# Attention's steps in hand-written slot tables, with the sums for late down operands moved later

**Profile.** The page is one execution under the profiler, slowest core; times in us unless marked ns, Lnnn a source line. Parts: engine busy times, 40 slices in busy tenths (PEclk is TensorE's granted clock), DMA queues, the critical chain, the costliest instruction groups (busy, mean ns, idle before and its releaser), DMA issues.

```text
span 1681.5 us, 26389 instructions
## 1 busy us (share of the span) xinstructions
PE 1601.1 (95%) x10582; PEld 1583.9 (94%) x10582; DVE 1049.7 (62%) x1201; ACT 904.7 (54%) x1156; POOL 237.5 (14%) x294
## 2 busy tenths in 40 slices
PE   7999998888899889899999999999999999999998
PEld 6999897888899879899999999999999999999998
DVE  6787785565574664664765855756747656537454
ACT  4675654634545535547545557455466455474442
POOL 5310120121120221211201101102012010000000
PEclk9999999999999999999999999999999999999999
DMA  5899898887989878898888998888888888988886
GB/s 194 309 347 359 342 372 335 291 261 262 299 304 337 288 255 275 267 355 273 281 262 262 311 304 264 274 269 270 309 295 277 264 262 260 336 267 270 265 266 219
DMA packets 138008, 483.82 MB, mean 288 GB/s; under 512 B 14752, under 2 KB 14752, under 8 KB 135840
## 3 DMA queue, kind: packets, MB, share of 16 engines
q1 hardware_dynamic: 134080, 472.70, 83.0%
q10 hardware_dynamic: 3808, 9.44, 1.4%
HBM read 405.67 MB, written 76.41 MB: 287 GB/s over the span
## 4 chain that ended last, share of the span: by engine, by line
PE 73%; DVE 10%; DMA 9%; ACT 4%; issue 3%; SPq 0%; DVEq 0%; ACTq 0%
PE a_ps L806 19%; PE a_ps L784 18%; PE b_ps L806 14%; PE b_ps L784 13%; DMA xa_dram<-probs 5%; PE a_ps L710 2%; DMA w_raw<-weights 2%; PE t_ps L664 2%; PE t_ps L677 2%; DMA ring<-w_dram 2%; DVE w_sum L1200 1%; DVE gq L1269 1%; PE t_ps L650 1%; DVE sp_lo L1285 1%; DVE probs L1147 1%
## 5 line engine op out<-in xcount | busy, mean ns | idle before, releaser
L784 PE MATMUL a_ps<-xc_hi,ring 128*128 128x360 f32 (+1 forms) x1536 | 390.1, 323 | 16.4 <-DVE gq L1244 8.3
L806 PE MATMUL a_ps<-sp_hi,ring 128*128 128x360 f32 (+1 forms) x1536 | 375.0, 323 | 5.3 <-DMA ring<-w_dram 5.3
L784 PE MATMUL b_ps<-xc_hi,ring 128*128 128x360 f32 (+1 forms) x1152 | 290.6, 318 | 4.2 <-DMA ring<-w_dram 1.8
L784 PEld LDWEIGHTS a_ps<-xc_hi,ring 128*128 128x128 f32 x1536 | 272.3, 191 | 19.4 <-DVE gq L1244 10.4
L806 PEld LDWEIGHTS a_ps<-sp_hi,ring 128*128 128x128 f32 x1536 | 273.1, 194 | 5.8 <-issue 5.7
L1285 DVE TENSOR_TENSOR sp_lo<-gq,sp_hi 128x1440 fp32r<-128x1440 f32 (+3 forms) x156 | 197.2, 1283 | 122.6 <-ACT sp_hi L979 122.4
L806 PE MATMUL b_ps<-sp_hi,ring 128*128 128x360 f32 (+1 forms) x1152 | 273.4, 316 | 0.0
L806 PE MATMUL a_ps<-sp_lo,ring 128*128 128x360 f32 (+1 forms) x768 | 247.3, 322 | 0.0
L784 PE MATMUL a_ps<-xc_lo,ring 128*128 128x360 f32 (+1 forms) x768 | 244.8, 319 | 0.0
L784 PEld LDWEIGHTS b_ps<-xc_hi,ring 128*128 128x128 f32 x1152 | 201.6, 188 | 6.2 <-ACT gq L1001 3.3
L806 PEld LDWEIGHTS b_ps<-sp_hi,ring 128*128 128x128 f32 x1152 | 198.6, 188 | 0.0
(11 more groups left out here) (168 smaller groups left out, 2508.6 us busy)
## 6 DMA issues: line engine op xcount, KB each, us to landing
ring<-w_dram SPq DMA_DIRECT2D x672, 512.0 KB, 4.5
w_dram<-w_stage SPq DMA_DIRECT2D x32, 1024.0 KB, 5.8
w_dram<-ring SPq DMA_DIRECT2D x48, 512.0 KB, 5.5
w_raw<-weights SPq DMA_DIRECT2D x16, 1024.0 KB, 6.2
k_stage<-kT SPq DMA_DIRECT2D x30, 288.0 KB, 5.4
q_sb<-qT SPq DMA_DIRECT2D x30, 288.0 KB, 5.7
v_stage<-vP SPq DMA_DIRECT2D x30, 288.0 KB
xa_dram<-probs SPq DMA_DIRECT2D x28, 288.0 KB, 5.3
```

The costliest lines, as they stand in the source:

```text
L784: last = nc.tensor.matmul(bank[:, half, 0:th], w, xc_of(x, th)[:, j, k, :], start=(first and k == 0 and i == 0), stop=(k == 1 and i == 2), ...
L806: last = nc.tensor.matmul(bank[:, m, 0:th], w, split_of(g, th, turn, 2 * c + half), start=(first and half == 0 and i == 0), stop=(end and ...
```

**Timings so far.**

- time, median of 3 runs: 1679.96 us (1674.05 to 1682.8)
- the profiled execution: 1683.26 us; its span 1681.5 us
- TensorE matmul busy: 1601.1 us (95%)
- VectorE busy: 1049.7 us (62%)
- ScalarE busy: 904.7 us (54%)
- GpSimd busy: 237.5 us (14%)
- TensorE busy in 200 to 300, 300 to 400, 400 to 500, 500 to 600, 600 to 700 us: 90.87, 84.15, 91.01, 91.86, 88.10 us
- TensorE busy in 800 to 900, 1000 to 1100, 1200 to 1300 us: 100.00, 99.22, 100.00 us
- mean granted clock of TensorE: 0.985

**Reference program.**

```python
def _attn_ref(q, k, v):            # q, k, v: 8 x 8 x 576 x 64
    k_p = k.reshape(B, H, Sp, pool, D).mean(axis=3)
    v_p = v.reshape(B, H, Sp, pool, D).mean(axis=3)
    scores = scale * np.matmul(q, k_p.transpose(0, 1, 3, 2))
    scores = scores - np.max(scores, axis=-1, keepdims=True)
    attn = np.exp(scores)
    attn = attn / (np.sum(attn, axis=-1, keepdims=True) + 1e-09)
    return np.matmul(attn, v_p)

def _moe_ref(x, w_in, w_out, s, b):   # x: 4608 x 512, w_in: 512 x 2048
    r = np.maximum(x @ w_in, 0.0)
    return (s * (r * r) + b) @ w_out

def _moe2_ref(x, w_in, w_out):
    h = x @ w_in
    return (h * (1.0 / (1.0 + np.exp(-h)))) @ w_out

x = _moe2_ref(_moe_ref(tokens(_attn_ref(q, k, v))))
```

**Modification.** Each pair's steps get a tuple of slots of its own, in which several steps can share a slot. The lookup gives a list of steps, and every engine does them in that order. In the down half, four `combine` calls (the sums for products 4 and 6) move from down slots 3, 5, 7 and 9 to 7, 9, 13 and 17. Three of the slots at which a unit's second layer prepares the next unit's input move later, and that input's load is issued two slots later and also waits for one of the moved sums.

```diff
+LATE_COMBOS = {7: (4, 0), 9: (4, 1), 13: (6, 0), 17: (6, 1)}
-XR_SLOTS = (15, 17, 19, 21, 23, 25, 27)
+XR_SLOTS = (17, 19, 20, 22, 23, 25, 27)
...
 TURN_NAMES = ("scores", "sub", "exp", "sum", "norm", "turn0", "lo0", "turn1", "lo1", "values0", "add0", "values1", "add1")
-SPACED = (0, 1, 2, 3, 4, 6, 7, 9, 10, 12, 13, 15, 16)
-OVER_EDGE = (0, 1, 2, 3, 4, 6, 7, 8, 9, 11, 12, 14, 15)
-TIGHT = (0, 1, 2, 3, 4, 6, 7, 8, 9, 11, 12, 13, 14)
-FIRST_TURNS = ((0, SPACED), (17, SPACED), (66, SPACED), (83, SPACED))
-SIX = tuple((2 + 15 * n, TIGHT) for n in range(6))
-FOUR = ((0, SPACED), (17, OVER_EDGE), (SLOTS, TIGHT), (SLOTS + 15, TIGHT))
+FIRST_TURNS = (
+    (0, 1, 1, 5, 5, 6, 7, 9, 10, 12, 12, 15, 16),
+    (17, 21, 21, 21, 23, 25, 27, 29, 30, 35, 35, 36, 37),
+    (66, 69, 70, 70, 72, 74, 74, 76, 77, 78, 78, 82, 82),
+    (83, 86, 86, 86, 87, 90, 90, 92, 92, 97, 98, 99, 99),
+)
+SIX = (
+    (1, 2, 4, 7, 8, 8, 10, 11, 11, 13, 13, 15, 15),
+    (17, 19, 19, 21, 21, 23, 24, 25, 26, 28, 28, 31, 31),
+    (34, 34, 34, 34, 34, 39, 39, 42, 43, 44, 45, 46, 46),
+    (47, 48, 49, 49, 51, 54, 54, 59, 60, 61, 62, 62, 62),
+    (64, 65, 65, 66, 68, 70, 71, 71, 71, 73, 75, 77, 77),
+    (79, 80, 80, 83, 83, 85, 85, 87, 87, 89, 90, 91, 91),
+)
+FOUR = (
+    (0, 3, 3, 4, 4, 6, 7, 9, 10, 12, 13, 15, 16),
+    (17, 19, 19, 23, 23, 23, 24, 26, 26, 28, 33, 35, 36),
+    (55, 57, 58, 60, 60, 62, 64, 65, 66, 68, 69, 70, 70),
+    (72, 73, 74, 77, 78, 78, 78, 81, 83, 85, 88, 89, 90),
+)
 UNIT_TURNS = (FIRST_TURNS, SIX, SIX, FOUR, FOUR, FOUR)
...
-    for s, slots in enumerate(UNIT_TURNS, -1):
-        for base, offsets in slots:
-            for i, name in zip(offsets, TURN_NAMES):
-                assert (s, base + i) not in table
-                table[s, base + i] = (name, t)
+    for s, pairs in enumerate(UNIT_TURNS, -1):
+        for slots in pairs:
+            for slot, name in zip(slots, TURN_NAMES):
+                table.setdefault((s, slot), []).append((name, t))
...
-def turn_at(s, slot):
-    return TURNS.get((s, slot), (None, None))
+def turns_at(s, slot):
+    return TURNS.get((s, slot), [])
...
                 if s:
                     sp.wait_ge(dlo_ready, (2 * s - 1) * SPLITS + PIECE_END[7])
+                    sp.wait_ge(combined, (2 * s - 1) * len(COMBOS) + COMBOS.index((4, 1, 0)) + 1)
...
-                    if layer and slot == SLOTS_UP + RING + 10 and s + 1 < UNITS:
+                        for turn in turns_at(*divmod(done, 2 * SLOTS)):
+                            attention(*turn)
+                    if layer and slot == SLOTS_UP + RING + 12 and s + 1 < UNITS:
                         load_x(s + 1)
...
-                if d in (3, 5):
-                    combine(ph, 4, idx - 1)
-                elif d in (7, 9):
-                    combine(ph, 6, idx - 3)
+                if d in LATE_COMBOS:
+                    combine(ph, *LATE_COMBOS[d])
```

More of the change, by code:

```diff
@@ L545, in _ @@
                     store_sum(q, i // 2 - 2)
-                attention(*turn_at(-1, slot))
+                for turn in turns_at(-1, slot):
+                    attention(*turn)
                 if slot == FSLOTS - 28:
@@ L553, in _ @@
                     if done >= 0:
-                        attention(*turn_at(*divmod(done, 2 * SLOTS)))
-                    if layer and slot == SLOTS_UP + RING + 10 and s + 1 < UNITS:
+                        for turn in turns_at(*divmod(done, 2 * SLOTS)):
+                            attention(*turn)
+                    if layer and slot == SLOTS_UP + RING + 12 and s + 1 < UNITS:
                         load_x(s + 1)
@@ L623, in _ @@
             for slot in range(FSLOTS):
-                attention(*turn_at(-1, slot))
+                for turn in turns_at(-1, slot):
+                    attention(*turn)
             for slot in range(PHASES * SLOTS):
-                attention(*turn_at(*divmod(slot, 2 * SLOTS)))
+                for turn in turns_at(*divmod(slot, 2 * SLOTS)):
+                    attention(*turn)
         @block.tensor
@@ L630, in attention @@
             def attention(turn, t):
-                if turn is None:
-                    return
                 buf = buffers(t)
@@ L831, in _ @@
                 for slot in range(SLOTS):
-                    attention(*turn_at(ph // 2, ph % 2 * SLOTS + slot))
+                    for turn in turns_at(ph // 2, ph % 2 * SLOTS + slot):
+                        attention(*turn)
                     if slot < SLOTS_UP:
```

**Effect.** The edit saved 2.7% of the run time.

The changed kernel takes 1635.82 us (median of 4 runs, 1632.91 to 1636.79) where the kernel before takes 1681.38 us beside it: a ratio of 0.973, 95% interval 0.969 to 0.977, or 46 us less. The forecast was 1650 us.

The account below looks back on a forecast made before the run. TensorE was taken to bound the kernel. Expected savings of 19 us from three waits, 5 us of other idle, 3 us from the clock and 3 us from the opening make 30 us off 1680: 1650 us, range 1628 to 1673.

Parts of the forecast that it names:

- units 0 and 1 hold the gain: Units 0 and 1, densest attention: five stretches from 200 to 700 us leave TensorE 54 us idle, the main room for gain.
- 3 us from the opening: Opening: its own attention pairs were expected to give 3 us.
- left at nothing: Later units: hardly anything to win, as TensorE has 1.2 us of idle in 900 to 1000 us.
- TensorE waits for VectorE's attention steps and two thirds of 28.6 us would go: Units 0 and 1: TensorE's waits for low parts, normed probabilities and summed values, 28.6 us, shrink by 19 us.
- the wait for the summed values: Units 0 and 1: TensorE's wait for VectorE's summed values, 6.8 us of the 28.6 us expected to shrink by two thirds.
- another 5 us of idle time would go: Units 0 and 1: a fifth of TensorE's other 25 us of idle goes, 5 us.
- the clock gives 3 us back: TensorE's granted clock dips less in the denser stream, giving some 3 us back.
- VectorE's standing still for the store: Units 0 and 1: VectorE waits 25.3 us for the previous pair's output store, which holds the next subtraction's buffer.
- VectorE's wait for ScalarE's high parts: Units 0 and 1: VectorE is late partly because it waits 40.7 us for ScalarE's high parts.
- the run from scores to norm pays in a slot without forming work: Attention pairs: the blocking run moves into slots with no forming work, as slot 34; no size of its own.
- the four sums moved out of the head of the down half: Crowded start of each down half: the prediction given names only two subtractions taken out, with no size for the sums.
- The feared other side: Packed steps hold VectorE through forming: 24 pairs cost TensorE 1 us each, giving 1692 us; slower by over 0.5%: chance 0.06.

**Why the prediction was right in direction and place, and where its sizes were off.**

**Main cause.** TensorE works its instructions in order and stood still in front of attention's transposes, because VectorE, also in order and crowded with the down half's operands, had not yet done the step that they read. The new tables put more slots between the two. In the first down halves of units 0 and 1 TensorE's idle time fell from 24.5 to 1.9 us, and the two halves from 137.5 to 104 us, 33.5 us of the 46. Undoing the new slots for two of the six pairs of each of these units, those beside and in the first down half, took the changed kernel from 1635.8 to 1661.4 us; undoing only their eight later steps gave 1650.6 us and stretched the two first down halves from 52.0 and 52.0 us to 63.0 and 64.5, with TensorE waiting up to 3.1 us for the low part before the second transpose. Undoing only the first five steps gave 1642.6 us and halves of 54.0 us. The larger weight of the later steps is clear in the halves; in the whole time (15 us against 7 us) the intervals of the two runs overlap. Most of what remains lies in the first up halves of units 0 and 1 (9 us) and in the later units (6 us), and a kernel in which only VectorE's wait for the store of the previous pair's output was removed gives nearly as much there, as said below.

**That units 0 and 1 hold the gain: right.** They gave 44 of the 46.5 us between the two profiled executions, units 2 to 5 gave 6, and the opening lost 3.5. The expected 3 us from the opening did not come. Its loss is not the change's either, as far as the runs show: the opening's idle time fell by 2 us (17.9 to 15.9), its busy time rose by 5.5 us at a granted clock of 0.96 in place of 0.99, and in four more kernels with the new slots the opening took 266 to 269.5 us, in two more with the old ones 267 and 269.5 us. The later units' 6 us had been left at nothing.

**That TensorE waits for VectorE's attention steps and two thirds of 28.6 us would go: nearly right.** The kinds of waits named were the right ones for the two transposes: over the whole span these fell from 25.0 to 3.1 us, 22 us. The third kind, the wait for the summed values, was expected to shrink with them and stayed (7.7 us before, 8.8 us after). Within units 0 and 1 the three fell from 28.6 to 7.7 us, 20.9 us where 19 were forecast.

**That another 5 us of idle time would go: undersized.** The idle time of units 0 and 1 fell from 54.0 us (480.0 - 426.0) to 25.3 us (436.0 - 410.7), 28.8 us where 24 were forecast with the three waits; without them it is 7.9 us where 5 were. TensorE's waits in the up products for quarters formed by VectorE fell from 9.6 to 2.2 us over the whole span.

**That the clock gives 3 us back: the term that was off most.** In units 0 and 1 the same matmuls were busy 425.96 us before and 410.74 us after, 15.2 us less, at a mean granted clock of 0.95 and then 0.98. As 28.8 us of idle time went too, about half a microsecond of busy time went with each idle microsecond. In the first down halves the clock was 0.93 and 0.91, and 1.00 after. The granted clock has two levels, 1.2 and 2.4 GHz, and a mean of 0.91 is a mix of them. In the kernel before it fell behind a wait: from 350 to 357 us TensorE was busy for 2.70 us and stood 4.30 us for the norm, at a granted clock of 0.99, and from 357 to 360 us the clock was 0.50. The Trainium skill (TensorE: Matmul & The Clock Gate, What's actually happening) has the throttled clock as the default, released by activity; the traces agree, as the clock rose to 1.00 in the very halves whose idle time went. In the whole span the gain in busy time is 11.7 us, as the opening's 5.5 us count against it and the later units add 2.0 us.

**That VectorE's standing still for the store was part of the cause: right, and worth more than was given to it.** With the output in a buffer of its own and the old tables the kernel took 1664.3 us, 18 us less than before, though the first down halves stayed at 66 and 67 us. It gave 7.5 us in the first up halves of units 0 and 1 and 6 us in units 2 to 4, nearly what the full change gives in those places (9 and 6 us). The new tables cut this wait from 25.3 to 6.2 us in 225 to 725 us. It overlaps with the other gains and is not added to them.

**That VectorE's wait for ScalarE's high parts makes it late: not tested.** The wait named, 40.7 us in units 0 and 1, was 21.0 us after; a second one of the kind rose from 13.3 to 19.3 us. No run changed it alone.

**That the run from scores to norm pays in a slot without forming work: right in sign, and small.** With the first five steps of two pairs back at their old slots the changed kernel took 1642.6 us, 7 us more. That run also brought the third pair's norm nearer to its transpose, from five slots to three, so the 7 us are for both.

**That the four sums moved out of the head of the down half would help: right only together with the tables.** With the old tables, and together with the three preparation slots and the input's load, they gave 1682.1 us, no change. Taking the three moves out of the changed kernel gave 1655.4 us. In that kernel TensorE waits 15.2 us for summed values where the full change has 8.8. The three moves were not tried apart, so which of them the packed tables need stays open; about 13 of the 19 us between the two traces lie in second down halves, and in unit 2's VectorE did such sums just ahead of the step that TensorE waited for, which points at the sums. One run of that kernel took 1643.4 us and the others 1655.4 to 1656.0, which leaves the size, 15 to 20 us, rough.

**The feared other side**, that packed steps would hold VectorE through a forming step, did not come. VectorE did the whole run from scores to norm in one stretch, 343.4 to 348.6 us, and the up products' wait for formed quarters shrank. Its price was also added up wrongly: 24 pairs at 1 us each are 24 us and would have given 1704 us, not 1692.

The terms of the trace add up to the 46.5 us: 20.9 us of the three waits, 7.9 us of other idle time and 15.2 us of busy time in units 0 and 1, 6 us in the later units, less 3.5 us in the opening. The forecast of 30 us was short mainly by the clock.

**What to carry to other kernels.**

When the bounding engine runs a fixed stream in order, look for its waits on side work and ask how many slots lie between a step and its reader on the *crowded* stretch, not on average: one or two slots were enough in most of this kernel and cost 3 to 4 us at a time where VectorE was behind. Count each such idle microsecond with the busy time that the lower clock adds, here 15.2 us beside 28.8 us. And try moves of scheduling together as well as alone: here moving the sums, the preparation slots and the load was worth nothing by itself and, roughly, 15 to 20 us behind the new tables.

**What was not expected of the hardware.**

The lower clock's share: 15.2 us of the 44 us by which units 0 and 1 became shorter were busy time of unchanged matmuls. And the weights' transfers run fuller: in the first down halves the DMA engines' busy share rose from 0.80 and 0.79 to 0.94 and 0.94 (269 and 265 GB/s to 321 and 322). TensorE's longest waits for these transfers, in the changed kernel:

```profile
PE a_ps L824 <- DMA ring<-w_dram: 5.6, 2, 3.3
PE a_ps L802 <- DMA ring<-w_dram: 3.8, 1, 3.8
```

They add up to about the same as before for these two lines (5.3 and 4.9 us), and none lies in the first down halves. So the fuller transfers cost nothing yet that the trace shows, but after the summed values they are the largest waits that TensorE has left. The second up half of unit 1 became 2 us longer (56.5 to 58.5 us), and not by transfers: TensorE waits there 4.3 us for attention's sums and for formed quarters, at a granted clock of 0.97.
